# One buffer of 128 values for every block of queries, in windowed attention ahead of two MLP mixers

### What does this kernel compute?

```python
scores = scale * np.matmul(q, k.transpose(0, 1, 3, 2))
rel = pos[:, None] - pos[None, :]
mask = (rel >= 0) & (rel < window)           # window = 64
scores = np.where(mask, scores, -1000000000.0)
scores = scores - np.max(scores, axis=-1, keepdims=True)
attn = np.exp(scores)
attn = attn / (np.sum(attn, axis=-1, keepdims=True) + 1e-09)
attn_out = np.matmul(attn, v)
...
X = np.fft.fft(np.fft.fft(x, axis=1), axis=2)
u = x + np.real(X)                           # then layer norm, MLP, token mixer, MLP
```

### What does the change do?

Nine buffers of values, one per block, take the place of five. Each block gets the 128 positions that its queries can see, so neighbouring blocks' buffers overlap in half of their content and the values are loaded nearly twice. Each block then has one product with all 128 rows, the wait between the two parts goes, the scores and the mask lose their swapped halves, and values are asked for three tiles ahead instead of two. Some buffers move in SBUF to make room.

```diff
+        at_kb = {0: 120, 2: 122.03125, 4: 124.0625, 6: 126.09375, 7: 128.125, -1: 130.15625, 1: 29.0625, 3: 152.5, 5: 203.75}
-        v_in = sb("v_in", [P, NT, H, D + 1], F32, 120)
+        v_in = {i: sb(f"v_in{n}", [P, H, D + 1], F32, at) for n, (i, at) in enumerate(at_kb.items())}
...
             def load_v(n):
                 b, t = divmod(n, NT)
-                need(sp, att_ready, min(n - NT + 2, (b - 1) * NT + NT))
-                lo = P * t + 1
-                for at, rows in ((0, P),) if t < NT - 1 else ((0, 48), (48, 15)):
-                    sp.dma_start(v_in[at:at + rows, t, :, 0:D],
-                                 v[b, :, lo + at:lo + at + rows, :].rearrange("h s d -> s h d")).then_inc(v_set[t], 16)
-
-            def load_v_first(b):
-                need(sp, att_ready, (b - 1) * NT + 1)
-                sp.dma_start(v_in[P - 1:P, NT - 1, :, 0:D], v[b, :, 0:1, :].rearrange("h s d -> s h d")).then_inc(v_first, 16)
+                need(sp, att_ready, n - NT + 1)
+                for i in A_CHUNK[t]:
+                    lo = WIN * i + 1
+                    for at, rows in {-1: ((WIN - 1, 1), (WIN, WIN)), 7: ((0, 112), (112, 15))}.get(i, ((0, P),)):
+                        sp.dma_start(v_in[i][at:at + rows, :, 0:D],
+                                     v[b, :, lo + at:lo + at + rows, :].rearrange("h s d -> s h d")).then_inc(v_set[t], 16)
...
-                if NT <= n + 2 < TILES:
-                    load_v(n + 2)
-                if t == 2 and b + 1 < B:
-                    load_v_first(b + 1)
+                if NT <= n + 3 < TILES:
+                    load_v(n + 3)
...
                             at = WIN + WIN * i + 1
-                            rhs = kT[part, pair, at:at + P].rearrange("p (a c) -> p a c", a=2)
-                            last = mm(ps[to, r, P * pair:P * pair + P].rearrange("p (a c) -> p a c", a=2), lhs,
-                                      rhs[:, ::-1, :] if i % 2 else rhs, start=True, stop=True)
+                            last = mm(ps[to, r, P * pair:P * pair + P], lhs, kT[part, pair, at:at + P], start=True, stop=True)
...
             def values(n):
                 b, t = divmod(n, NT)
                 pe.wait_ge(pT_copied, 2 * n + 2)
-                pe.wait_ge(v_set[t], (32 if t == NT - 1 else 16) * (b + 1))
-                if t == 0:
-                    pe.wait_ge(v_first, 16 * (b + 1))
+                pe.wait_ge(v_set[t], (48, 32, 16, 32, 48)[t] * (b + 1))
                 need(pe, xs_ready, n)
-                def part(g, blk, rows, v_tile, start, stop):
+                for g in range(H):
                     head = 2 * (g % 4) + g // 4
-                    to = slice(0, 65) if t == 2 else slice(WIN * blk, WIN * blk + WIN)
-                    return mm(ps[to, 3 + g // 4, (D + 1) * (g % 4):(D + 1) * (g % 4 + 1)],
-                              pT[rows, n % 2, g, to], v_in[rows, v_tile, head, :], start=start, stop=stop,
-                              skip_group_check=blk == 0)
-
-                for g in range(H):
-                    if t != 2:
-                        part(g, 1, slice(0, P), A_CHUNK[t][1] // 2, True, True)
-                    last = part(g, 0, slice(0, WIN), (A_CHUNK[t][0] + 1) // 2, g % 4 == 0, False)
-                last.then_inc(newer_half, 1)
-                pe.wait_ge(newer_half, n + 1)
-                for g in range(H):
-                    last = part(g, 0, slice(WIN, P), (A_CHUNK[t][0] // 2) % NT, False, True)
+                    for blk, i in enumerate(A_CHUNK[t]):
+                        to = slice(0, 65) if t == 2 else slice(WIN * blk, WIN * blk + WIN)
+                        last = mm(ps[to, 3 + g // 4, (D + 1) * (g % 4):(D + 1) * (g % 4 + 1)], pT[:, n % 2, g, to],
+                                  v_in[i][:, head, :], start=True, stop=True)
                 last.then_inc(att_ready, 1)
```

More of the change, by code:

```diff
@@ L63, in band @@
         return (ahead >= 0) & (ahead < WIN)
-    def halves(ok, swap):
-        return np.concatenate([ok[:, WIN:], ok[:, :WIN]], 1) if swap else ok
     natural, turned = band(p + WIN - 1 - j), band(2 * WIN - 1 - p - j)
@@ L71, in constants @@
     mask = []
-    for ok, chunks in zip((first, natural, band(full + WIN - 1 - j), turned, end), A_CHUNK):
-        blocks = [halves(ok, i % 2) for i in chunks]
-        mask.append(np.where(full < WIN, blocks[0], blocks[-1]) if len(blocks) == 2 else blocks[0])
+    for ok in (first, natural, band(full + WIN - 1 - j), turned, end):
+        mask.append(ok)
     mask = np.where(np.stack(mask, 1), 0.0, MASKED).astype(np.float32)
@@ L139, in build @@
         rsum = sb("rsum", [P, 4, H], F32, 145)
-        mirror = sb("mirror", [P, B, 2], mybir.dt.int32, 205.8125)
+        mirror = sb("mirror", [P, B, 2], mybir.dt.int32, 154.53125)
         xs = [sb(f"xs{n}", [P, NT, C], F32, 76 + 10 * n) for n in range(2)]
@@ L147, in build @@
         eoh = sb("eoh", [P, 2, 2, LC], F32R, 114.03125)
-        eoh_end = sb("eoh_end", [P, 2, LC], F32R, 203.75)
+        eoh_end = sb("eoh_end", [P, 2, LC], F32R, 205.78125)
         seqh = sb("seqh", [P, KT, 2, KC], F32R, 158.75)
@@ L163, in build @@
         ubE = [sb("ubE0", [P, SUB, C], F32, 176.75), ub[1]]
-        un = sb("un", [P, 2, C], F32, 154.5)
-        st = sb("st", [P, SUB, 16], F32, 158.5)
+        un = sb("un", [P, 2, C], F32, 154.5625)
+        st = sb("st", [P, SUB, 16], F32, 158.5625)
         hh_ = sb("hh", [P, 2, BLK], F32R, 128)
@@ L202, in build @@
         v_set = [sem(f"v_set{t}") for t in range(NT)]
-        v_first = sem("v_first")
         q_flipped = sem("q_flipped")
@@ L215, in build @@
         pT_copied = sem("pT_copied")
-        newer_half = sem("newer_half")
         att_ready = sem("att_ready")
@@ L362, in _ @@
             sp.wait_ge(cleared, 1)
-            load_v_first(0)
             load_v(0)
@@ L1109, in _ @@
             nc.vector.memset(qR[:, :, 0:1], 0.0)
-            nc.vector.memset(v_in[:, NT - 1, :, 0:D], 0.0)
-            nc.vector.memset(v_in[:, :, :, D:D + 1], 1.0)
+            for i in (-1, 7):
+                nc.vector.memset(v_in[i][:, :, 0:D], 0.0)
+            for tile_ in v_in.values():
+                nc.vector.memset(tile_[:, :, D:D + 1], 1.0)
             nc.vector.memset(qs[:, :], 0.0).then_inc(dve_step, 1)
```

### What did one profiled run look like?

The page is one execution under the profiler, slowest core; times in us unless marked ns, Lnnn a source line. Parts: engine busy times, 40 slices in busy tenths (PEclk is TensorE's granted clock), DMA queues, the critical chain, the costliest instruction groups (busy, mean ns, idle before and its releaser), DMA issues.

```text
span 1063.8 us, 15302 instructions
## 1 busy us (share of the span) xinstructions
PE 1032.5 (97%) x6064; PEld 910.7 (86%) x6064; DVE 317.0 (30%) x556; ACT 227.6 (21%) x528; POOL 190.4 (18%) x220
## 2 busy tenths in 40 slices
PE   4999999999999999999999999999999999999997
PEld 3777888887899999999999999987899998999996
DVE  1344344445323222222222222245222212221211
ACT  3343345333211111111111111121111111111110
POOL 0413043313797100000000007900000000000000
PEclk9676779677999999999999999999999999999999
DMA  9443431115501100101001034468201010101000
GB/s 219 106 91 84 101 95 56 40 31 168 189 1 46 60 1 22 38 0 59 0 0 60 1 103 126 139 208 260 76 1 60 1 59 0 59 1 60 1 30 30
DMA packets 96393, 71.24 MB, mean 67 GB/s; under 512 B 58896, under 2 KB 73936, under 8 KB 96340
## 3 DMA queue, kind: packets, MB, share of 16 engines
q1 hardware_dynamic: 95700, 68.39, 22.5%
q0 software_dynamic: 640, 2.10, 0.5%
HBM read 51.59 MB, written 18.88 MB: 66 GB/s over the span
## 4 chain that ended last, share of the span: by engine, by line
PE 93%; DMA 2%; DVE 1%; issue 1%; ACT 1%; SPq 1%; DVEq 0%; ACTq 0%
PE ps L638 25%; PE ps L640 24%; PE ps L639 24%; PE ps L708 11%; PE ps L694 3%; PE ps L658 3%; PE ps L682 2%; PE ps L810 1%; DMA yd<-x_out 1%; DMA u_out<-yd 1%; DMA ubE<-u_out 1%; DVE yd L1336 0%; DMA mask<-in_mask 0%; DVE xdl L922 0%; SPq L442 0%
## 5 line engine op out<-in xcount | busy, mean ns | idle before, releaser
L638 PE MATMUL ps<-unh,w1h 128*128 128x384 f32 x672 | 229.2, 341 | 0.1
L1297 DVE SCALAR_TENSOR_TENSOR hl<-ps,hh 128x384 fp32r<-128x384 f32 x168 | 93.7, 558 | 452.4 <-ACT hh L1055 452.4
L640 PE MATMUL ps<-unh,w1l 128*128 128x384 f32 x672 | 226.7, 337 | 0.0
L639 PE MATMUL ps<-unl,w1h 128*128 128x384 f32 x672 | 225.8, 336 | 0.0
L640 PE MATMUL ps<-w2h,hl 128*128 128x512 f32 x504 | 199.4, 396 | 0.0
L639 PE MATMUL ps<-w2l,hh 128*128 128x512 f32 x504 | 199.1, 395 | 0.0
L1055 ACT ACTIVATE hh<-ps 128x384 fp32r<-128x384 f32 x168 | 82.6, 492 | 538.8 <-PE ps L640 538.8
L638 PE MATMUL ps<-w2h,hh 128*128 128x512 f32 x504 | 196.1, 389 | 0.0
L638 PEld LDWEIGHTS ps<-unh,w1h 128*128 128x128 f32 x672 | 126.5, 188 | 6.2 <-DVE unl L1237 0.6
L639 PEld LDWEIGHTS ps<-unl,w1h 128*128 128x128 f32 x672 | 126.4, 188 | 5.3
L640 PEld LDWEIGHTS ps<-unh,w1l 128*128 128x128 f32 x672 | 126.1, 188 | 0.0
(11 more groups left out here) (116 smaller groups left out, 946.5 us busy)
## 6 DMA issues: line engine op xcount, KB each, us to landing
w_raw<-in_moe_w_ch SPq DMA_DIRECT2D x28, 256.0 KB, 4.3
xt<-x_out SPq DMA_DIRECT2D x20, 256.0 KB, 3.6
ub<-u_mid SPq DMA_DIRECT2D x6, 768.0 KB, 4.6
x_out<-ub SPq DMA_DIRECT2D x6, 768.0 KB, 3.6
q_in<-in_q SPq DMA_DIRECT2D x16, 256.0 KB, 3.5
k_in<-in_k SPq DMA_DIRECT2D x16, 256.0 KB, 4.6
v_in<-in_v SPq DMA_DIRECT2D x16, 256.0 KB, 4.3
w_raw<-in_moe_w_ch SPq DMA_DIRECT2D x4, 1024.0 KB, 6.5
```

The costliest lines, as they stand in the source:

```text
L638: mm(out_, lhs[0], rhs[0], start=first, stop=False)
L639: mm(out_, lhs[0], rhs[1], start=False, stop=False)
L640: return mm(out_, lhs[1], rhs[0], start=False, stop=last)
L1297: nc.vector.scalar_tensor_tensor(hl_[:, j % 2, :], ps[:, j % 4, 0:BLK], 0.0, hh_[:, j % 2, :].bitcast(F32), ALU.max, ALU.subtract)\
```

### How fast was the old version?

| | |
|---|---|
| time, median of 3 (lowest to highest) | 1065.1 us (1059.85 to 1071.42) |
| the profiled execution: its time, its span | 1065.93 us, 1063.8 us |
| mean granted TensorE clock | 0.942 |
| busy over the span: PE, PEld, DVE, ACT, POOL | 97%, 86%, 30%, 21%, 18% |
| share of the ending chain: PE; the products of values (L708) | 93%; 11% |
| values (L708): records on PE, first and last start | 896, 30.9 to 261.0 us |
| scores (L682): records, first and last start | 576, 15.5 to 236.9 us |
| VectorE, mask added (L1125), mean of one | 1223 ns, x20 |
| ScalarE, exponential (L960), mean of one | 396 ns, x160 |
| transfers of values | 16 of 256 KB, 4.3 us from issue to landing |
| DMA busy share, 0 to 25 us | 1.15, at 216 GB/s |

### What was predicted before the run?

TensorE's in-order program was taken to bound attention, until the softmax chain becomes the wait. Savings of 16 x 4.1 + 4 x 1.2 = 70 us, less 15 to 25 us of waits, net about -50: 1016 us, range 995 to 1040.

### What happened to the run time?

Faster: a run takes 8.6% less time than it did.

| | before | after |
|---|---|---|
| median (lowest to highest) | 1067.93 us (1059.85 to 1071.42) | 975.23 us (972.47 to 975.82) |
| ratio, 95% interval | | 0.9137, 0.9077 to 0.9196 |
| span, mean granted clock of the profiled run | 1063.8 us, 0.942 | 973.1 us, 0.983 |
| first MLP product starts at | 284.36 us | 190.61 us |

The kernel is 8.6% faster, 92.7 us by the medians. In the two traces the first product of the first MLP starts 284.36 - 190.61 = 93.75 us earlier, so all of it was gained in the attention and Fourier stage; what follows took 3 us more (973.1 - 190.61 = 782.5 us, before 1063.8 - 284.36 = 779.4 us).

What follows compares the result with a forecast made beforehand.

Steps and rivals of the forecast that it cites:

- the mechanism that the forecast was built on: Values in two-block tiles: 129 ns a record comes from mixing 128-row with 64-row products, not from the clock.
- The step that failed: Transposes behind the values: without the slow part they may run near full clock, up to 1 us a tile; not summed.
- The old tiles: Values before the change: a two-block tile takes 4.13 us for 32 records plus 1.99 us for 16, taken as 6.1 us.
- The pace of the new products: Values in two-block tiles: uniform products take about 69 ns a record, 32 of them in 2.2 us.
- The third set of products: Values: the extra pass goes, 1.99 us in a two-block tile; a one-block tile saves one pass, 1.2 us.
- What is given back to waits: Attention: masked sum, row maximum, exponentials and queued Fourier work are no longer covered by values; 15 to 25 us lost.
- the semaphore: Values in two-block tiles: 0.2 us of semaphore wait is saved per tile.
- The doubled transfers: Values' loads: some 4.6 MB more; the first batch's delay q and k by a few us at the start.
- The way to be slower: Attention: extra transfers and softmax chain keep tiles' old pace, idle time holds clock at 0.50; 1080 us. Slower by over 1%: 0.02.
- the milder miss: Values: the 129 ns a record stay and only the third set goes, giving about 1035 us.

### Why was the prediction right about the way and wrong about the size?

The forecast was 1016 us, 995 to 1040; the kernel took 975.23 us. It was a sum: in each of the 16 tiles of two blocks, 6.1 us of products of values become 2.2 us of uniform ones and 0.2 us of waiting go, the 4 tiles of one block save one pass of 1.2 us, together 70 us; of these 15 to 25 us are given back to waits. The direction was right, and so was the mechanism that the forecast was built on, that mixed 128-row and 64-row products are slow; the gain was too small by 41 us.

**The main cause.** In the old loop a product of 128 rows and one of 64 rows took turns, and TensorE lost time at every change of form. With nothing but the old kernel's products sorted by form, the time fell from 1068.85 to 994.49 us, 74 of the 92.7 us. With nothing but every second product of the new kernel cut to 64 rows, it rose from 975.23 to 1029.15 us. The sorted kernel has one change of form per two-block tile where the old has fifteen, and the records take 2.16 us where they took 4.13, so a change costs (4.13 - 2.16) / 14 = 0.14 us at full clock against sorted products. Against products of one form that take turns between column halves, 1.08 us in the new kernel and 3.96 us with every second one cut to 64 rows, both at a clock of 1.00, it is (3.96 - 1.08) / 15 = 0.19 us. Turns between column halves alone cost nothing (34 ns a record); but in both mixed loops each change of rows was also a change of column half, and a loop that mixes rows within one half was not run. The Trainium skill, on the page "TensorEngine Tiling (Array Packing)" under "Key Properties", says that a change of tiling mode, not merely of tile, drains TensorE; by that rule the mixed loop is the slow one, and these runs agree. The runs give the cost of a change, not what the engine does in that time.

The table splits the stage up to the first MLP product, each from its profiled run, in us. "Rest" is TensorE's busy time less that of the values.

| kernel | stage | values | rest | not busy |
|---|---|---|---|---|
| before | 284.3 | 115.4 | 145.0 | 23.9 |
| after, one block's products of 64 rows | 248.5 | 80.8 | 144.6 | 23.1 |
| before, sorted by form | 210.7 | 63.6 | 120.8 | 26.3 |
| before, all products of 64 rows | 208.0 | 48.0 | 129.8 | 30.2 |
| after, one block after the other | 189.9 | 36.5 | 120.9 | 32.5 |
| after | 190.6 | 23.7 | 126.9 | 40.0 |

**The step that failed: the clock had no term in the sum.** The forecast said that the transposes "may run near full clock, up to 1 us a tile more", and then summed 70 - 20 = 50 us without it. The granted clock from the first product of values to the first MLP product was 0.77 before and 0.92 after, and 0.99 with the old products merely sorted. From before to after, the products that the change did not touch became 145.0 - 126.9 = 18.1 us shorter; sorting alone took 145.0 - 120.8 = 24 us off them.

The old tiles were priced with a mixed clock as well. The 6.1 us of a two-block tile are 4.13 us, read at a clock of 0.99, and 1.99 us for the third set (the second parts, in a pass of their own), read at 0.50. Where the clock is 1.00 that set takes 1.14 us, so the sum held some of the clock's gain without saying so. And not every tile took 6.1 us: three had 6.52 us in the first 32 records alone, at a clock of 0.50. Sixteen tiles at 6.1 us and four at 2.3 us make 107 us, and the values took 115.4, 8.6 us more.

Sorting took 115.4 - 63.6 = 52 us off the values. Changes of form at full clock account for 16 x 1.97 = 32 us of them; the other 20 us are, by this estimate, records that no longer run at half clock. With the 24 us off the untouched products, about 44 of the 74 us that sorting gave are the clock.

What TensorE had done before its clock fell: 4.15 us of mixed products, shown as busy for all but 0.05 us of their stretch. It does not fall behind every such tile. Here is one of two tiles in the same trace that kept a clock of 1.00 through the mixed products and the third set behind them:

```profile
165.90:170.00 4.10, 4.10 (x35) 2.98 (x32) 3.41 (x5) 0.19 (x1) 1.95 (x4) 1.00 0.00 0
170.10:171.20 1.10, 1.10 (x17) 1.03 (x17) 0.00 (x0) 0.00 (x0) 1.10 (x2) 1.00 0.52 121
```

"TensorE: Matmul & The Clock Gate" in the Trainium skill, under "What's actually happening", says that how busy TensorE was recently decides between two rates, 1.2 and 2.4 GHz. Our rows at 0.50 and 1.00 fit these two rates. They also show a stretch that is busy throughout in the profile and has the lower rate behind it, so the profile's busy time does not tell whether the clock will fall.

**The pace of the new products: wrong, and most of it went into waits.** Forecast were 32 records in 2.2 us; they took 1.08 us, since neighbours in different column halves overlap, as the scores of the kernel before, 28 records in 1.04 us, had already shown. In TensorE's time that is 16 x 2.2 + 4 x 1.1 = 39.6 us forecast and 23.7 us measured. With all products of one block ahead of the other's they took 1.83 us and the kernel 974.49 us against 975.23. But the profiled runs behind these differ in clock. At nearly the same one (0.997 and 0.998) the run with 1.83 us took 972.17 us and that with 1.08 us 966.67: TensorE is busy 12.5 us more, 929.6 against 917.1 us, and 5.5 us of it reach the end. So some 5 us of the miss hang on this step, read from one run of each on two chips.

**The third set of products: right at the old clock.** Its price in the forecast was 16 x (1.99 + 0.2) + 4 x 1.2 = 40 us. The new kernel with one block's products cut to 64 rows is, in its products of values, the old one without this set and its wait, mixed products and fallen clock included, and took 1068.85 - 1029.15 = 39.7 us less. Once the products are sorted, it is worth half: from the old kernel sorted by form to the new one without turns the values go from 63.6 to 36.5 us, TensorE waits 6 us more, and 994.49 becomes 974.49 us, 20 us in all.

**What is given back to waits: the mechanism right, the size in part by luck.** Forecast were 15 to 25 us. TensorE's time that is not busy grew from 23.9 to 40.0 us, by 16.1: 8.9 us are transposes of probabilities held up by the masked sum of the next tile, 6.3 us Fourier products behind VectorE's sums (7.6 us where 1.3 were). But with products at 1.83 us, nearer to the 2.2 us that the forecast assumed, it grew by 8.6 us only, to 32.5. The size came out because the products were faster than forecast.

Added up, 91.7 us off the values and 18.1 off the rest, less 16.1, make the 93.7 us of the stage. The forecast had 50, so 43 us were missed: 18.1 us of untouched products and 8.6 us of slower old tiles, both put down to the clock by these rows, and 15.9 us of pace, most of which would otherwise have been waits. The waits, forecast at 20 us less 3 of the semaphore, came out within 1 us.

**The doubled transfers: wrong.** A few us at the start were allowed for them, and 4.6 MB; HBM reads rose from 51.59 to 55.78 MB, by 4.2. With the transfers of values halved the kernel's run at clock 0.998 took 966.72 us, with all of them 966.67.

**The way to be slower did not come about.** It asked for tiles that keep their old pace while the clock stays at 0.50; the clock rose because the slow products were gone. Nor did the milder miss, in which the 129 ns a record stay and only the third set goes, for 1035 us: 34 ns were measured. Its price was about right, since the kernel that does just this, the new one with one block's products cut to 64 rows, took 1029.15 us.

### What carries over to other kernels?

Look for products of different row extents that take turns on TensorE, and sort them by form before anything is rebuilt: here one loop split into two gave 74 of 92.7 us with no new buffer or transfer. When such a group is slow at full clock, look at the clock of the stretch behind it too, and give what it gives back a term in the sum, for the untouched products as well. Once TensorE no longer is the only limit, a still faster product turns into waits.

### What did the runs show that was not expected?

The clock can fall behind products that fill TensorE's row: in the new kernel with one block's products cut to 64 rows they are busy for 4.25 of 4.25 us, and the transposes behind them run at 0.50. Behind the sorted products of the old kernel the transposes ran at 1.00, and the stage at 0.99.

Runs of one kernel differ by some 10 us, the old one's too (1059.85 to 1071.42 us). Two profiled runs of the new kernel show where its difference arises: at the end of attention TensorE waits 4.4 us for VectorE, and the Fourier products behind it start at or near half clock. In one run the clock came back within some us, in another it stayed down. First the run of 966.67 us, then that of 975.06 us:

```profile
161.80:165.50 3.70, 3.58 (x15) 3.15 (x15) 3.10 (x4) 0.08 (x1) 3.62 (x4) 0.58 0.38 107
169.00:177.00 8.00, 6.51 (x46) 5.91 (x46) 2.24 (x5) 1.75 (x5) 7.53 (x11) 1.00 0.31 108
```

```profile
160.10:163.90 3.80, 3.80 (x15) 3.33 (x15) 3.13 (x4) 0.00 (x0) 3.72 (x5) 0.50 0.43 89
169.00:177.00 8.00, 8.00 (x30) 7.13 (x31) 0.76 (x2) 0.35 (x1) 6.26 (x8) 0.50 0.24 80
```

In the same 8 us the first gets through 46 records and the second through 30. What decides which of the two happens was not tried.
